# Another order of blocks, loads and low parts in the prologue of a fused attention and MLP kernel

### Which function is being tuned?

```python
x = attention(q, k, v)                      # 2304 x 512, softmax under a mask
h = x @ w_in;  g = np.maximum(0.01 * h, h)  # 512 -> 2048
x1 = g @ w_out                              # 2048 -> 512
a = x1 @ w1;  b = x1 @ w2                   # 512 -> 1024 each
out = (a * b @ w3) @ w_last                 # 1024 -> 1024 -> 512
```

### Which lines change?

`WC_BLOCKS` runs the first halves of chunks 0 to 3, then their second halves; before, it ran two first halves and two second halves, and then whole chunks. The second half of `w_last` (`m` blocks 4 to 7) is loaded in step 1, no longer in step 0. In each step's list one ring block comes first, then attention's `v` and `qk`, then the `m` blocks and the other ring blocks; before, all `m` and ring blocks stood ahead. On GpSimd `low_v` of a step stands ahead of the step's `low_k` and `low_q`, and the crossing mask is made in step 2, no longer in step 0.

```diff
--- before.py
+++ after.py
@@ -119,7 +119,7 @@
 
 PRE_STEPS = GROUPS + 2
 STORE_LAG = 4
-WC_BLOCKS = [(0, 0), (1, 0), (0, 1), (1, 1)] + [(c, h) for c in range(2, CF) for h in range(2)]
+WC_BLOCKS = [(c, h) for h in range(2) for c in range(BANKS)] + [(c, h) for c in range(BANKS, CF) for h in range(2)]
 WC_QUARTERS = [(p, k) for p in range(2 * CF) for k in range(4)]
 
 
@@ -154,10 +154,10 @@
         return []
     if i < 0:
         return [("ring", 0), ("m", 0), ("qk", 0), ("m", 1), ("v", 0), ("m", 2), ("m", 3), ("ring", 1), ("qk", 1)]
-    w_out2 = {0: (4, 5, 6, 7)}.get(i, ())
-    ring = range(blocks_by(i - 1) if i else 2, blocks_by(i))
-    attn = [("v", i + 1), ("qk", i + 2)]
-    return [*(("m", k) for k in w_out2), *(("ring", p) for p in ring), *(x for x in attn if x[1] < GROUPS)]
+    w_out2 = {1: (4, 5, 6, 7)}.get(i, ())
+    ring = [("ring", p) for p in range(blocks_by(i - 1) if i else 2, blocks_by(i))]
+    attn = [x for x in (("v", i + 1), ("qk", i + 2)) if x[1] < GROUPS]
+    return [*ring[:1], *attn, *(("m", k) for k in w_out2), *ring[1:]]
 
 
 def fused_kernel(nc, attn_qk, attn_v, w_in, w_out, w_1, w_2, w_3, w_last, w_c, out):
@@ -417,13 +417,13 @@
                                    qk_hi[:, g % 2, QCOLS:].bitcast(F32), ALU.subtract).then_inc(k_lo_made, 1)
 
             for i in range(-1, PRE_STEPS):
+                if 0 <= i < GROUPS:
+                    low_v(0, i)
                 for kind, x in pre_items(i):
                     if kind == "qk":
                         low_k(0, x)
                         low_q(0, x)
-                if 0 <= i < GROUPS:
-                    low_v(0, i)
-                if i == 0:
+                if i == 2:
                     crossing_mask()
                 for s in range(splits_by(i - 1), splits_by(i)):
                     low_ring(splits(0, s), s % RING, s % RAW)
```

### Where does the old version spend its time?

How to read it: one execution, slowest core, us unless ns; L and a number is a source line. 1 busy time by engine, 2 the same in 40 slices (tenths; PEclk the granted TensorE clock), 3 DMA queues, 4 the chain that set the end, 5 groups by cost and what they waited for, 6 DMA issues and landing times.

```text
span 883.9 us, 12339 instructions
## 1 busy us (share of the span) xinstructions
PE 855.5 (97%) x4352; PEld 697.1 (79%) x4352; DVE 475.7 (54%) x868; ACT 351.7 (40%) x921; POOL 466.4 (53%) x384
## 2 busy tenths in 40 slices
PE   7899999999999999999999999999999999999998
PEld 3565787788778878787788888888888888888887
DVE  1567457466652566557634675566548842136530
ACT  2675344345432453455424453555334420012212
POOL 3555566666644567666654676666623433324220
PEclk9999999999999999999999999999999999999999
DMA  9673544444434344444353444444422222222001
GB/s 247 179 203 93 193 106 123 123 127 139 120 114 131 84 123 123 125 144 127 111 149 86 118 131 140 136 122 122 142 85 60 60 72 59 74 60 57 16 19 55
DMA packets 59004, 99.37 MB, mean 112 GB/s; under 512 B 8768, under 2 KB 19008, under 8 KB 58944
## 3 DMA queue, kind: packets, MB, share of 16 engines
q1 hardware_dynamic: 54528, 93.87, 37.4%
q10 hardware_dynamic: 4416, 4.72, 1.5%
HBM read 91.75 MB, written 6.82 MB: 112 GB/s over the span
## 4 chain that ended last, share of the span: by engine, by line
PE 56%; DMA 17%; POOL 17%; ACT 4%; SPq 4%; issue 2%; DVE 0%; POOLq 0%; ACTq 0%
PE unit_ps L890 39%; DMA qk_raw<-attn_qk 17%; PE unit_ps L849 5%; POOL w_lo L399 5%; POOL k_lo L416 5%; PE score_ps L913 5%; POOL qk_hi L410 4%; ACT qk_hi L621 4%; POOL v_lo L404 3%; PE turn_ps L913 2%; PE o_ps L913 2%; SPq L303 2%; SPq L313 1%; PE o_ps L836 1%; PE score_ps L814 1%
## 5 line engine op out<-in xcount | busy, mean ns | idle before, releaser
L399 POOL TENSOR_TENSOR w_lo<-w_raw,w_hi 128x512 fp32r<-128x512 f32 x224 | 321.5, 1445 | 235.3 <-DVE w_hi L463 228.9
L890 PE MATMUL unit_ps<-x_hi,w_hi 128*128 128x512 f32 x512 | 205.7, 402 | 0.0
L890 PE MATMUL unit_ps<-x_lo,w_hi 128*128 128x512 f32 x512 | 203.7, 398 | 0.0
L890 PE MATMUL unit_ps<-x_hi,w_lo 128*128 128x512 f32 x512 | 203.2, 397 | 0.0
L890 PE MATMUL unit_ps<-g_hi,w_hi 128*128 128x512 f32 x384 | 152.0, 396 | 0.0
L890 PE MATMUL unit_ps<-g_lo,w_hi 128*128 128x512 f32 x384 | 150.3, 391 | 0.0
L890 PE MATMUL unit_ps<-g_hi,w_lo 128*128 128x512 f32 x384 | 149.7, 390 | 0.0
L463 DVE CAST w_hi<-w_raw 128x512 fp32r<-128x512 f32 x218 | 121.7, 570 | 44.0 <-PE unit_ps L890 20.6
L416 POOL TENSOR_TENSOR k_lo<-qk_raw,qk_hi 128x448 fp32r<-128x448 f32 x48 | 57.1, 1190 | 139.3 <-ACT qk_hi L621 139.3
L890 PEld LDWEIGHTS unit_ps<-x_hi,w_lo 128*128 128x128 f32 x512 | 97.7, 191 | 22.8
L890 PEld LDWEIGHTS unit_ps<-x_hi,w_hi 128*128 128x128 f32 x512 | 97.6, 191 | 20.2 <-issue 0.2
(11 more groups left out here) (106 smaller groups left out, 1266.9 us busy)
## 6 DMA issues: line engine op xcount, KB each, us to landing
w_raw<-w SPq DMA_DIRECT2D x80, 256.0 KB, 3.5
qk_raw<-attn_qk SPq DMA_DIRECT2D x96, 208.0 KB, 3.8
w_raw<-w_in SPq DMA_DIRECT2D x64, 256.0 KB, 2.8
w_raw<-w_out SPq DMA_DIRECT2D x64, 256.0 KB, 2.7
w_raw<-w_c SPq DMA_DIRECT2D x32, 256.0 KB, 3.4
v_raw<-attn_v SPq DMA_DIRECT2D x48, 128.0 KB, 3.7
out_t<-tmp ACTq DMA_DIRECT2D x16, 256.0 KB, 2.0
m_raw<-w_last SPq DMA_DIRECT2D x8, 256.0 KB, 6.6
```

Source lines behind the costliest of these rows:

```text
L399: pool.tensor_tensor(w_lo[:, slot, :], w_raw[:, raw_slot, :], w_hi[:, slot, :].bitcast(F32), ALU.subtract).then_inc(w_lo_made, 1)
L890: last = pe.matmul(unit_ps[u % BANKS][:], w[:, s % RING, cols], main_part(m, k) if stage == "h" else m[:, k0 + k, :], start=first and k == ...
```

### How fast was the old version?

| | us |
|---|---|
| time, median of 3 runs | 882.81 (881.07 to 886.75) |
| the profiled execution's own time | 885.93 |
| its span in the profile | 883.9 |
| TensorE busy | 855.5 (97%) |
| prologue, until the first `L890` matmul | 91.35 |

### What did the forecast say?

The prediction took TensorE to bound the kernel from about 27 us. Step 2 shrinking from 10.46 to 5.14 us saves 5.3 us, all on the path: 882.8 - 5.3 = 877.5 us, range 875.0 to 881.5.

### Did it help?

The kernel needs nearly the same time, 0.45% less.

| | before | after |
|---|---|---|
| time, median of 20 runs (us) | 886.25 (879.82 to 889.57) | 881.43 (877.71 to 884.51) |
| span of the profile | 883.9 | 880.7 |
| TensorE's wait for `v_lo` in the prologue | 3.4 | none |
| prologue, until the MLP's matmuls (chain) | 91.35 | 85.20 |
| the rest of the span | 792.6 | 795.5 |

The ratio of the mean times is 0.9955, 95% interval 0.9935 to 0.9975: 4.0 us faster (2.2 to 5.8); the medians lie 4.8 us apart. That is small, and its interval lies clear of 1. The kernel before ran at 882.81 us in the three runs ahead of the prediction and at 886.25 over all twenty; its runs spread over 10 us.

A forecast was written before the change was run, and what follows sets the result against it.

The forecast's parts named there:

- The chain of causes: Prologue step 2: qk_raw lands near 15.6 us instead of 20.9, v_lo no longer stands behind group 2, the 3.4 us wait goes.
- the bytes ahead of the load: Loads ahead of group 2's qk_raw: 1,280 KB leave the front of the queue, 5.3 us at 247 GB/s.
- The sum: Step 2 of the prologue falls from 10.46 us to an undisturbed 5.14, saving 5.3 us: 882.8 - 5.3 = 877.5 us.
- step 2 lasts 10.46 us: Prologue step 2 before the change runs from 21.72 to 32.18 us, against 5.14 us for an undisturbed step.
- the slow clock: Behind the v_lo wait, four matmul instructions take 3.46 us where later ones take 1.77; granted clock 0.83 for 20 to 30 us.
- the base: Whole kernel before the change: 882.8 us, from which the forecast subtracted 5.3 us.
- The chances: Whole kernel: 0.07 faster by over 1%, 0.90 within 1%, 0.03 slower by over 1%.
- All on the path: TensorE bounds the kernel from about 27 us, so the 5.3 us saved in the prologue should come off the end.
- The way to slower that the prediction named: Moved w_last blocks hold up group 4's load and step 3's products: two 5.3 us stalls replace one, about 888 us.
- The first 21 us barely move: Start of the kernel, ahead of the stall in step 2: its times stay nearly as before.

### Why was the prediction right in its mechanism and too large in its sum?

**The main cause.** In step 2 of the prologue TensorE stood still for `v_lo` of group 0, because GpSimd made group 2's `k_lo` and `q_lo` first, and these hung on a load that had six blocks (1.5 MB) of its step ahead of it. The change removed that stall: the prologue from the first product of step 0 on took 75.2, 77.0 and 77.9 us in three profiles with the prologue of before, and 72.5 in all three with the changed order of loads and blocks (72.47 to 72.50). That is 2.7 to 5.4 us, 4.2 on average, beside 4.0 us (2.2 to 5.8) in the times. Step 2 alone makes the difference: it took 10.46, 7.87 and 9.64 us before, and 5.15 in all three after.

**The chain of causes, right.** The prediction said that group 2's `qk_raw` would land near 15.6 us instead of 20.9, that TensorE would find `v_lo` ready, and that step 2 would take an ordinary 5.14 us. In the three profiles with the new order of loads and blocks the load was copied at 15.9 to 17.2 us, the wait was gone, and step 2 took 5.15. In the three with the old order it was copied at 20.9, 19.8 and 19.0, so that the copy came 3.4 us earlier on average and not 5.3; it was enough. The prediction priced this by the bytes ahead of the load. What the traces show is that SyncE issued it 2.2 to 3.0 us earlier; from issue to copy it took 8.3 to 10.3 us with six blocks of its step ahead of it and 8.2 to 9.3 with one. The Trainium skill says that each DMA engine takes a ring's descriptors in order ("DMA: Bandwidth & Descriptors", section "Queues, rings and completion order"). These runs don't show how much of the earlier landing is that and how much the earlier issue.

**The sum, too large: the term that was mis-sized.** The step that failed is "step 2 lasts 10.46 us", from which the prediction took a saving of 5.3. It was read from a single execution and taken for what the kernel does, and it was the longest of three: step 2 took 7.87 us in a second profile of the same kernel and 9.64 in a third, of a kernel with the same prologue. Two things in it vary from one execution to the next. The wait itself was 3.4, 2.5 and 2.6 us, as the load landed differently. And the slow matmuls behind it, 1.7 us, came after the waits of 3.4 and 2.6 us and not after that of 2.5, where the granted clock stayed at 1.00. Over the three, the saving of the step is 4.2 us on average. (The prediction showed the slow clock by 3.46 us from the timeline beside 1.77 from the chain, two views that count ends differently; in the timeline alone the pair is 3.46 and 1.91. The sum does not rest on it.) The Trainium skill says that the number of slow matmuls at a kernel's start differs from run to run ("TensorE: Matmul & The Clock Gate", section "What's actually happening"). The three profiles show the like behind a wait: half the clock (1.2 GHz of 2.4) behind two of them, the full clock behind the third.

**The time, 877.5 us, too low.** Measured were 881.43 us, at the edge of the range. Of the difference 3.4 us are the base, the other mis-sized term: the prediction subtracted from 882.81, the median of three runs, and twenty runs of the kernel before gave 886.25 (25 and 11 further ones 883.7 and 886.0). The runs spread by 10 us, and waits behind the prologue are the likely reason: with attention's later loads issued one slot earlier these waits fell from 14.9 us (before) and 18.5 (after) to 0.7, and the spread to about 3 us. The chances put "within 1%" first, and 0.45% is within it; yet the move is clear of its interval.

**"All on the path", right.** The prediction said that a microsecond won in the prologue comes off the end. With the later waits removed in both kernels, the changed one was 3.55 us faster, and behind the first 40 us of the MLP the two rests (what follows the prologue) agreed within 0.1 us. With the waits in place, three profiles with a short prologue (the whole change, the change with GpSimd's order put back, GpSimd's order alone) had rests of 793.2 to 795.5 us, and three with a long one 789.5 to 792.6. The difference lies in the scores' waits for `qk_raw`, 16.0 to 18.5 us and 12.4 to 15.3: without them the six rests are 775.8 to 777.9 us, the short and the long prologues mixed (the shortest is the one profile of the six whose rest has no stretch at half the clock). Whether it is chance that the short prologues met the longer waits is open; the two measured differences, 4.0 and 3.55 us, leave little room for more.

**Which part did it.** Either of the two breaks the chain. With GpSimd's order put back the prologue was as short as with the whole change (72.47 us from step 0's first product), and with GpSimd's order alone nearly (73.54). The order of blocks is a condition of the later load of `w_last`: with the old one TensorE waited 4.67 us for its second half, and the gain was gone (1.0022 of the time before). The way to slower that the prediction named, the moved `w_last` blocks holding up step 3, did not come about: TensorE waited for them nowhere in that step.

**"The first 21 us barely move", right, though the two profiles seemed to deny it.** The products of step 0 started 0.8 us earlier after the change; over eight profiles, of these two kernels and their variants, they start between 12.43 and 13.96 us, the earliest with the old loads, the latest with the new.

### What carries over to other kernels?

A stall in one profile tells you where the program is weak, not what the stall costs: profile the same kernel again before its length goes into a sum, and the more so when a slow clock follows it. Look for a program order that puts an operand needed later ahead of one needed now, on the queue and on the engine that works it off; breaking the chain at one of the two places may bring nearly all. And a load whose lead is short by a little in dozens of places can cost more than the one stall that catches the eye: one slot more of lead took 24 us off this kernel.

### What did the runs show of the hardware?

In the first 40 us of the MLP, the same matmuls start every 0.2333 us in some executions and every 0.2400 in others, at a granted clock of 1.00 in all: the 169th starts 40.25 us after the first in three of the eight profiles and 41.32 to 41.34 in five. It follows neither the prologue's length nor the order of the loads (with the later loads early, the kernel before had the short one and the changed kernel the long one). No run shows the reason.

A wait of TensorE of 2.57 us was followed by matmuls at half the clock, one of 2.49 us was not. The length of the wait does not decide it alone: between 100 and 800 us, where the longest wait is 2.0 us, five of the six profiles with the later loads at their old place have one stretch at half the clock, in the first profile of before behind a wait of 1.47 us (timeline, then the stretch, whose third number from the end is the granted clock):

```profile
250.21 0.30 PE L814 MATMUL score_ps<-qk_hi 128*96 128x128 f32 x1 [1.47 <-POOL qk_hi L410]
```

```profile
251.60:255.00 3.40, 3.40 (x10) 2.62 (x9) 2.69 (x5) 1.65 (x8) 3.04 (x3) 0.50 0.36 95
```

Twelve `L890` matmuls there took 4.39 us in the chain, 2.82 elsewhere, so each such stretch costs about 1.6 us of a rest. The two profiles with the later loads early, whose waits stay under 0.3 us there, have none.

Behind the prologue, `qk_raw` was copied 4.1 to 6.5 us after its issue in the six profiles with the short lead, and the scores followed the copy by 3.2 us at the least. So most of the 36 groups show their load's landing in TensorE's time as long as the lead is short: the profiles count 23 to 30 waits.
